# Turning the rectified rows of the expert stage by GpSimd copies and 32x32 VectorE transposes instead of TensorE transposes

**Profiler page.** How to read it: one execution, slowest core, us unless ns; L and a number is a source line. 1 busy time by engine, 2 the same in 40 slices (tenths; PEclk the granted TensorE clock), 3 DMA queues, 4 the chain that set the end, 5 groups by cost and what they waited for, 6 DMA issues and landing times.

```text
span 652.6 us, 12578 instructions
## 1 busy us (share of the span) xinstructions
PE 631.3 (97%) x4110; PEld 490.3 (75%) x4111; DVE 458.3 (70%) x713; ACT 388.9 (60%) x501; POOL 59.6 (9%) x85
## 2 busy tenths in 40 slices
PE   8899989999999999999999999899999999999996
PEld 6677757777776777776668888678878888888884
DVE  6999999998788689775778678564743563355463
ACT  2899768896678686786877472343622342262270
POOL 4100000000300001200001222001010010000101
PEclk9999998999999999999999999989999999999999
DMA  9904365200433000525000732563641371155250
GB/s 267 281 2 157 137 161 194 65 2 1 139 123 128 2 1 9 189 90 170 1 1 8 263 97 89 189 207 120 185 138 48 108 223 45 47 177 161 62 163 6
DMA packets 46248, 72.69 MB, mean 111 GB/s; under 512 B 9299, under 2 KB 19027, under 8 KB 46208
## 3 DMA queue, kind: packets, MB, share of 16 engines
q1 hardware_dynamic: 27568, 56.66, 27.4%
q10 hardware_dynamic: 15600, 6.35, 4.5%
q0 software_dynamic: 3040, 9.13, 3.7%
HBM read 60.87 MB, written 12.16 MB: 112 GB/s over the span
## 4 chain that ended last, share of the span: by engine, by line
PE 57%; DVE 19%; issue 12%; ACT 6%; DMA 2%; ACTq 2%; POOL 1%; DVEq 0%; POOLq 0%
PE PS L788 17%; PE PS L817 16%; PE PS L681 11%; PE PS L626 4%; PE PS L797 2%; DVE qq L1581 2%; DVE ww L1569 2%; DVE qq L1564 2%; ACT ww L1096 2%; PE PS L578 1%; DVE gl L1587 1%; PE PS L562 1%; DMA yg<-by_expert 1%; DVE WL L1436 1%; PE PS L662 1%
## 5 line engine op out<-in xcount | busy, mean ns | idle before, releaser
L681 PE MATMUL PS<-WH,gh 128*128 128x512 f32 x256 | 103.7, 405 | 3.2 <-DVE WL L1436 1.9
L681 PE MATMUL PS<-WH,gl 128*128 128x512 f32 x256 | 100.6, 393 | 0.0
L681 PE MATMUL PS<-WL,gh 128*128 128x512 f32 x256 | 100.5, 392 | 0.0
L1212 ACT ACTIVATE hh<-PS 128x512 fp32r<-128x512 f32 x40 | 22.0, 596 | 87.0 <-PE PS L797 47.4
L1663 DVE TENSOR_TENSOR WL<-raw,WH 128x1024 f32 (+1 forms) x48 | 55.8, 1217 | 15.3 <-ACT WH L1186 15.2
L681 PEld LDWEIGHTS PS<-WH,gh 128*128 128x128 f32 x256 | 48.5, 189 | 21.2 <-issue 8.5
L817 PE MATMUL PS<-WH,hh 128*128 (+1 forms) x160 | 63.0, 394 | 0.1
L1186 ACT ACTIVATE WH<-raw 128x1024 f32 (+1 forms) x48 | 47.6, 1054 | 25.7 <-issue 11.6
L817 PE MATMUL PS<-WH,hl 128*128 (+1 forms) x160 | 62.4, 390 | 0.0
L817 PE MATMUL PS<-WL,hh 128*128 (+1 forms) x160 | 62.3, 389 | 0.0
L681 PEld LDWEIGHTS PS<-WH,gl 128*128 128x128 f32 x256 | 48.5, 189 | 10.7
(11 more groups left out here) (282 smaller groups left out, 1210.7 us busy)
## 6 DMA issues: line engine op xcount, KB each, us to landing
raw<-in_w SPq DMA_DIRECT2D x48, 512.0 KB, 5.2
raw<-in_w_in SPq DMA_DIRECT2D x36, 512.0 KB, 5.0
zy<-by_expert ACTq DMA_DIRECT2D x76, 64.0 KB, 2.9
raw<-in_w_out SPq DMA_DIRECT2D x8, 512.0 KB, 6.4
by_expert<-junk SPq DMA_DIRECT2D x1, 2080.0 KB, 9.8
wr<-in_w_in SPq DMA_DIRECT2D x4, 512.0 KB, 9.9
x_0a<-in_x SPq DMA_DIRECT2D x8, 128.0 KB, 4.5
x_1a<-in_x SPq DMA_DIRECT2D x8, 128.0 KB, 5.7
```

The source lines that it names most:

```text
L681: mm = pe.matmul(PS[:, 2 + t, :], a[:, v % 2, e, t * P:t * P + P], w[:, 8 + p, e * 512:e * 512 + 512], start=(p == 0 and e == 0 and i == 0 ...
```

**Old kernel.**

| | before |
|---|---|
| time, median of 3 runs | 654.71 us (653.77 to 655.85) |
| the profiled execution: time, span | 654.47 us, 652.6 us |
| PE (TensorE matmul) busy | 631.3 us, 97% |
| DVE (VectorE) busy | 458.3 us, 70% |
| ACT (ScalarE) busy | 388.9 us, 60% |
| POOL (GpSimd) busy | 59.6 us, 9% |
| granted TensorE clock, mean | 0.991 of full speed |

**Reference program.**

```python
def _moe2_ref(x, expert_emb, tau, w1, w2):           # x: 2176 x 512
    xn = x / (np.linalg.norm(x, axis=-1, keepdims=True) + 1e-06)
    en = expert_emb / (np.linalg.norm(expert_emb, axis=-1, keepdims=True) + 1e-06)
    logits = xn @ en.T / tau
    expert_idx = np.argmax(logits, axis=1)
    ...                                              # softmax of the logits: probs
    gate_w = probs[np.arange(N), expert_idx]
    for e in range(E):                               # E = 8
        mask = expert_idx == e
        h = np.maximum(x[mask] @ w1[e], 0.0)         # w1[e]: 512 x 1024
        out[mask] = gate_w[mask, None] * (h @ w2[e]) # w2[e]: 1024 x 512
```

**Modification.** The TR calls in the loop are gone. For tiles 2 to 19 (of 0 to 20) GpSimd copies blocks of `hsb` between groups of 32 partitions into `zh` (16 copies of 32x128 for each half of the 1024 columns, the source read with a step of four elements), and VectorE turns `zh` into `ht` by one operation of 32x32 transposes for each half; `h_hi` and `h_lo` read `ht` in SBUF in place of PSUM. The columns are now dealt to the eight chunks with a step of four (`w2_v` and the remaining TR follow). GpSimd's loop copies tile t, then issues the output of tile t-1, and copies the next only when that output has landed. In the flagged bodies the first four weight blocks are split after `relu` and `y_hi` (ScalarE) and after `y_lo` (VectorE), not ahead of them. `PB` in the loop begins with the first half of the columns, when that half is ready.

```diff
--- before.py
+++ after.py
@@ -251,6 +251,9 @@
         zy = put("zy", [P, 4, P])
         yt = put("yt", [P, KT, P])
         gt = put("gt", [P, 2])
+        put = overlay(qq_at)
+        zh = put("zh", [P, 2, 4, 4, 32])
+        ht = put("ht", [P, FT, P])
 
 
         def heads(j):
@@ -339,6 +342,7 @@
         e0_rdy, e1_rdy, e2_rdy = sem("e0_rdy"), sem("e1_rdy"), sem("e2_rdy")
         tb_v, tab_rdy = sem("tb_v"), sem("tab_rdy")
         in_yg, in_zy, in_gt, zy_t = sem("in_yg"), sem("in_zy"), sem("in_gt"), sem("zy_t")
+        zh_rdy, zh_t = [sem("zh_rdy0"), sem("zh_rdy1")], [sem("zh_t0"), sem("zh_t1")]
         ty_t, yh_rdy, yl_rdy, gid_rdy = (sem(n) for n in ("ty_t", "yh_rdy", "yl_rdy", "gid_rdy"))
         p1_mm, hs_rdy, hh_rdy, hl_rdy, tr_t = (sem(n) for n in ("p1_mm", "hs_rdy", "hh_rdy", "hl_rdy", "tr_t"))
         p2_mm, o_rdy, o_out = sem("p2_mm"), sem("o_rdy"), sem("o_out")
@@ -350,7 +354,7 @@
         x_v = x.rearrange("b h (p u t) d -> b u p h (t d)", u=2, p=32)
         w_out_v = w_out.rearrange("(m j p) n -> m p j n", p=P, j=2)
         w1_v = w1.rearrange("e (p k) f -> e p k f", k=KT)
-        w2_v = w2.rearrange("e (m j p) n -> (e m) p j n", p=P, j=2)
+        w2_v = w2.rearrange("e (j p r s) n -> e j r p s n", j=2, r=2, s=2)
         scr_v = scratch.rearrange("(e r) c -> r e c", e=E)
 
         block = ctx.enter_context(nc.Block())
@@ -416,7 +420,7 @@
                     if b < KT:
                         sp.dma_start(raw[:, b % NSTAGE], w1_v[bass.ds(e, 1), :, b].rearrange("o p f -> (o p) f")).then_inc(in_raw[b % NSTAGE], 16)
                     else:
-                        sp.dma_start(raw_v[:, b % NSTAGE], w2_v[bass.ds(e * (BLK - KT) + (b - KT), 1)].rearrange("m p j n -> (m p) j n")).then_inc(in_raw[b % NSTAGE], 16)
+                        sp.dma_start(raw_v[:, b % NSTAGE], w2_v[bass.ds(e, 1), (b - KT) // 2, (b - KT) % 2].rearrange("o p s n -> (o p) s n")).then_inc(in_raw[b % NSTAGE], 16)
 
             sp.wait_ge(e0_rdy, 1)
             expert(sp.value_load(etab[0:1, E_FIRST:E_FIRST + 1], min_val=0, max_val=E - 1), 0)
@@ -510,15 +514,35 @@
             scatter("z")
 
             pool.wait_ge(tab_rdy, 1)
-            tiles = pool.value_load(etab[0:1, E_TILES:E_TILES + 1], min_val=NT, max_val=WT)
-            with pool.Fori(0, tiles) as t:
-                pool.wait_ge(o_rdy, t + 1)
-                pool.wait_ge(oi_rdy, t + 1)
+            less4 = pool.value_load(etab[0:1, E_LESS4:E_LESS4 + 1], min_val=NT - 4, max_val=WT - 4)
+
+            def out_rows(t):
+                pool.wait_ge(o_rdy, at(t, 1, 1))
+                pool.wait_ge(oi_rdy, at(t, 1, 1))
                 pool.sem_inc(begun, 1)
                 g.indirect_dma_start(out=out, out_offset=bass.IndirectOffsetOnAxis(ap=oidx[:, 0:1], axis=0),
                                      in_=osb[:], in_offset=None,
                                      bounds_check=out_end, oob_is_err=False).then_inc(o_out, 16)
-            pool.wait_ge(o_out, 16 * tiles)
+
+            def h_spread(t, j):
+                pool.wait_ge(hs_rdy, at(t, 2, j + 1))
+                pool.wait_ge(zh_t[j], at(t, 1, -2))
+                pool.wait_ge(o_out, at(t, 16, -16))
+                pool.sem_inc(begun, 1)
+                for q in range(4):
+                    for s in range(4):
+                        g.tensor_copy(zh[32 * q:32 * q + 32, j, s], hsb[32 * s:32 * s + 32, 512 * j + P * q:512 * j + P * q + P]
+                                      .rearrange("p (f k) -> p k f", k=4)).then_inc(zh_rdy[j], 1)
+
+            out_rows((0, 0))
+            with pool.Fori(0, less4 + 1) as i:
+                h_spread((i, 2), 0)
+                h_spread((i, 2), 1)
+                pool.wait_ge(zh_rdy[1], at((i, 2), 16, -16))
+                out_rows((i, 1))
+            out_rows((less4, 2))
+            out_rows((less4, 3))
+            pool.wait_ge(o_out, 16 * (less4 + 4))
 
         @block.tensor
         def _(pe):
@@ -794,7 +818,7 @@
                 for j in js:
                     pe.wait_ge(hs_rdy, at(t, 2, j + 1))
                     for m in range(4):
-                        mm = pe.transpose(PS[:, 3 + j, m * P:m * P + P], hsb[:, (4 * j + m) * P:(4 * j + m + 1) * P], ident[:])
+                        mm = pe.transpose(PS[:, 3 + j, m * P:m * P + P], hsb[:, 512 * j + m:512 * j + 512:4], ident[:])
                     mm.then_inc(tr_t, 1)
 
             def PB(t, ms=range(FT), end=False, at_place=None):
@@ -802,7 +826,7 @@
                 early = first(t) or second(t)
                 if first(t):
                     pe.wait_ge(y_ea, len(UNITS))
-                pe.wait_ge(hl_rdy, at(t, 2, 1 if early and ms[-1] < 4 else 2))
+                pe.wait_ge(hl_rdy, at(t, 2, 1 if ms[-1] < 4 else 2))
                 if not early and not end:
                     pe.wait_ge(o_rdy, at(t))
                 if not first(t):
@@ -965,13 +989,12 @@
             with pe.Fori(0, less4) as i:
                 t = (i, 3)
                 here = place(t)
-                TR(after(t, -1))
                 PA(t, at_place=here)
                 prev = place(after(t, -1))
-                PB(after(t, -1), at_place=prev)
+                PB(after(t, -1), range(4), at_place=prev)
+                PB(after(t, -1), range(4, FT), at_place=prev)
             last = (less4, 3)
             here = place(last)
-            TR(after(last, -1))
             PA(last, at_place=here)
             prev = place(after(last, -1))
             PB(after(last, -1), (0, 1), at_place=prev)
@@ -1199,17 +1222,27 @@
 
             def relu(t, j):
                 act.wait_ge(p1_mm, at(t, 2, j + 1))
-                if not first(t):
-                    act.wait_ge(tr_t, at(t, 2))
+                if second(t):
+                    act.wait_ge(tr_t, 2)
+                elif not first(t):
+                    act.wait_ge(tr_t, 4)
+                    act.wait_ge(zh_rdy[j], at(t, 16, -32))
                 a.activation(hsb[:, j * 512:j * 512 + 512], PS[:, j, :], ACT.Relu).then_inc(hs_rdy, 1)
 
             def h_hi(t, j, end=False):
-                act.wait_ge(tr_t, at(t, 2, j + 1))
+                if end:
+                    act.wait_ge(tr_t, 5 + j)
+                elif first(t) or second(t):
+                    act.wait_ge(tr_t, at(t, 2, j + 1))
+                else:
+                    act.wait_ge(zh_t[j], at(t, 1, -1))
                 if second(t) and j == 0:
                     act.wait_ge(pb_half, 1)
                 elif not first(t) and not end:
                     act.wait_ge(p2_mm, at(t))
-                a.activation(hidden(end)[0][:, 4 * j:4 * j + 4, :], PS[:, 3 + j, :].rearrange("p (k m) -> p k m", k=4), ACT.Copy).then_inc(hh_rdy, 1)
+                by_pe = end or first(t) or second(t)
+                h = PS[:, 3 + j, :].rearrange("p (k m) -> p k m", k=4) if by_pe else ht[:, 4 * j:4 * j + 4, :]
+                a.activation(hidden(end)[0][:, 4 * j:4 * j + 4, :], h, ACT.Copy).then_inc(hh_rdy, 1)
 
             t0 = (0, 0)
             left, right = slice(0, 1), slice(1, 2)
@@ -1371,9 +1404,11 @@
             h_hi(t1, 0)
             h_hi(t1, 1)
             y_hi(t2)
+            act.wait_ge(tab_rdy, 2)
+            start = start_of((0, 3))
+            less4 = act.value_load(etab[0:1, E_LESS4:E_LESS4 + 1], min_val=NT - 4, max_val=WT - 4)
             act.wait_ge(tab_rdy, 3)
-            less4 = act.value_load(etab[0:1, E_LESS4:E_LESS4 + 1], min_val=NT - 4, max_val=WT - 4)
-            load_turned((0, 3), start_of((0, 3)))
+            load_turned((0, 3), start)
 
             def body(t, flag):
                 start = start_of(after(t, 2))
@@ -1381,13 +1416,12 @@
                     o = act.value_load(tab[0:1, bass.ds(at(t, 1, T_ORD), 1)], min_val=0, max_val=E - 1)
                     base = act.snap((o + 1) * BLK)
                     slot = act.value_load(tab[0:1, bass.ds(at(t, 1, T_OTHER), 1)], min_val=0, max_val=8)
-                    if not first(t):
-                        act.wait_ge(p1_mm, at(t, 2))
-                    for b in range(KT):
-                        whi(base, b, slot)
                 relu(t, 0)
                 relu(t, 1)
                 y_hi(after(t))
+                if flag:
+                    for b in range(KT):
+                        whi(base, b, slot)
                 load_turned(after(t, 2), start)
                 h_hi(t, 0)
                 h_hi(t, 1)
@@ -1681,8 +1715,15 @@
             def h_lo(t, j, end=False):
                 dve.wait_ge(hh_rdy, at(t, 2, j + 1))
                 hi, lo = hidden(end)
-                v.tensor_tensor(lo[:, 4 * j:4 * j + 4, :], PS[:, 3 + j, :].rearrange("p (k m) -> p k m", k=4),
+                by_pe = end or first(t) or second(t)
+                h = PS[:, 3 + j, :].rearrange("p (k m) -> p k m", k=4) if by_pe else ht[:, 4 * j:4 * j + 4, :]
+                v.tensor_tensor(lo[:, 4 * j:4 * j + 4, :], h,
                                 hi[:, 4 * j:4 * j + 4, :].bitcast(F32), ALU.subtract).then_inc(hl_rdy, 1)
+
```

(9 more changed lines are left out.)

**Effect.** Change in run time: +25.7%.

The changed kernel took 823.1 us (median of 4 runs, 822.14 to 823.7), the one before 654.7 us: the ratio is 1.257, 95% interval 1.2552 to 1.2588. The profiled execution took 822.53 us, its span is 820.8 us. So the change makes the kernel 168 us slower; the prediction had the side right and 143 us too little of it.

What follows compares the result with a forecast made beforehand. TensorE bounds the old loop at 11.77 us a tile; GpSimd's 11.5 us round would pace the new one. -5 us from rounds plus 30 us of waits gave +25 us: 680 us, range 641 to 712.

Steps and rivals of the forecast that it cites:

- GpSimd's round at 11.5 us: Expert stage, per tile: 8 us copies + 2.7 landing + about 0.8 issue and semaphores; 18 x (11.5 - 11.77) = -5 us.
- mutual waiting: Five weight-loading bodies: copies and 40 VectorE operations of 1.2 us (46 us) wait for one another, adding 30 us to GpSimd's rounds.
- a closed round that sets the pace: GpSimd copies a tile, issues the previous output, copies again only after its landing 2.7 us later; GpSimd, not TensorE, paces.
- the size of one copy: GpSimd's 32 copies of 32x128 a tile: 0.22 to 0.28 us each without waits, together 7 to 9 us.
- about 14 us of TensorE's time would come off the path: Expert loop: eight transposes, 0.8 us a tile, leave 18 of 21 tiles, if replacements hide under about 10.95 us a tile.

**Why the direction was right and the size wrong.**

The change takes the eight transposes a tile off TensorE and gives 32 GpSimd copies a tile in their place. The kernel went from 654.7 to 823.1 us because GpSimd, not TensorE, now sets the pace of the expert stage: a plain tile's round on GpSimd takes 19.10 us, 15.27 us of it copies, where TensorE needed 11.77 us a tile. 17 rounds of 7.33 us more are 125 us, tiles that load weights add 34 us, and the start and end of the stage about 10 us.

So the side came out right by another term than the forecast's. It reckoned GpSimd's round at 11.5 us, over the 10.95 us of a TensorE tile without transposes but under the old 11.77 us, so that the round alone would have gained 5 us; its loss of 25 us came whole from 30 us of mutual waiting in the tiles that load weights. Measured, the round alone loses 125 us, and the mutual waiting 25 us.

**That the copies, the wait for the output and some overhead form a closed round that sets the pace** was right. The forecast gave the round 3.5 us beside the copies (landing 2.7, issue and semaphores 0.8); measured were 3.83 us (0.92 to the issue, 0.98 of issue, 1.93 to the next copy). It named one path for this, the landing of the output, and in the changed kernel's plain rounds this is the one that ends last. But a second is only some 0.3 us shorter: VectorE's turn of the copied blocks (`h_turn`), ScalarE's high part and its next rectifier, one behind the other. In the kernel with contiguous copies the round was 15.97 us; with the rectifier moved ahead it was 15.66 us, with no output written 15.73 us, with both 13.03 us.

**The step that failed is the size of one copy.** The forecast took a row of 286 ns for a contiguous copy, expected less where none waits for the one before, gave the read with a step of four elements no cost that it named, and put 0.22 to 0.28 us, 8 us a tile. Measured: 15.27 / 32 = 0.477 us. Three things make it up. The read with a step of four elements takes 395 ns in place of 287 ns; with contiguous reads, and the step put on VectorE, the kernel took 765.96 us, 57 us less. A copy that changes its group of 32 partitions starts 0.08 us later than one that does not, so that such copies stand 0.055 us apart and do not overlap: 16 strided ones alone took 7.19 us, 0.45 us each. And even in plain tiles two copies take 0.75 to 0.77 us, beside two-input operations of VectorE that make low parts (0.76 and 0.89 us): 0.7 us a tile, which is most of the rest to 0.477 us. With 15.27 in place of 8 us, the forecast's own sum gives 15.27 + 3.5 = 18.8 us a round, 18 x (18.8 - 11.77) = 126 us, plus its 30 us for the weight tiles: 811 us. The largest term that is missing in it is one that the forecast did not name: in tiles that load weights the copies also wait for ScalarE, which rectifies late, 15 us in all.

**That VectorE's two-input subtractions hold the copies up** was right, and so was its size. It was read from one copy of 851 ns among three of 502 ns, thin evidence but sound: that copy began at 13.5 us, beside the only two-input operation of VectorE there (13.07 to 13.95 us). The forecast was 30 us; with the 40 subtractions in the loop replaced by one-input transposes the changed kernel took 798.4 us, 25 us less, and the 32 copies of a weight tile took 15.46 us in place of 18.94 us. The copies timed alone show the same: 7.19 us for 16 of them, 11.78 us beside five two-input subtractions (the first five copies took 1.28 to 1.40 us each, as long as a subtraction, the others 0.39 to 0.41 us), 7.23 us beside one-input transposes. This is what the Trainium skill states, page "SBUF — State Buffer", section "SBUF: two separate sides": a VectorE operation with two SBUF inputs and a GpSimd operation that reads SBUF hold a shared pair of ports for a whole instruction, and the other one waits. The trace agrees, with these figures.

**That about 14 us of TensorE's time would come off the path** was right only as a bound. Off the path, TensorE's time is worth nothing: in the loop of the changed kernel it waits 102.4 us for low parts. Where the gain could show, with half of the columns left on TensorE and the others in contiguous copies, plain tiles took 11.40 us in place of 11.77, as 0.8 us for eight transposes says; but tiles that load weights took up to 16.4 us on GpSimd, and the kernel 671.45 us. Freed of the two-input subtractions it still took 658.15 us. Even with contiguous copies, no output written and the rectifier moved, all columns by GpSimd need 13.03 us a tile. So the trade is lost by the copies' own length, not by the waits around them alone.

**The other parts of the change.** The new order of the bodies that load weights has no share in the loss: put alone into the kernel before, it took 653.35 us, ratio 0.9976 (0.9962 to 0.9990). The new order of w2's rows and the second product in two halves were not run alone; that they cost nothing is argued from the sum of the rounds, which leaves no room for them. In the version with half of the columns two costs of a tile that loads weights are left, the subtractions and the rectifier that comes late on ScalarE, and they partly cover each other: with the subtractions replaced, the round of such a tile and the next together fell by only 3.0 us (28.98 to 25.99), and with the rectifier moved ahead not at all (29.02). Both away at once, in this version, was not run, and so it is open whether it could pass the kernel before. Copies that do not wait for the output's landing at all, with the output still written, were not tried either.

**What to carry to other kernels.**

Before work is moved to an engine that seems free, multiply its count by its start-to-start time in just that form (stride, change of partition group, number of instructions), not by the duration of a similar row; 32 small copies at 0.48 us cost 15 us to save 0.8 us of TensorE. An idle engine that enters a loop brings its closed round with it: add up all that must happen between its last instruction of one tile and its first of the next, and compare that with the pace of the bottleneck. Look also for two-input VectorE operations that will run beside copies on GpSimd: timed alone, five of them of 1.29 us let just five copies through.

**What the runs showed of the hardware that was not expected.**

- A GpSimd copy of 32x128, 32x256 and 32x512 float32 takes 287, 393 and 607 ns: about 0.18 us fixed and 0.83 ns an element of a partition. Of 128 partitions instead of 32 it takes 285 ns: more partitions cost nothing, more instructions do.
- A read step of four float32 elements doubles the part per element on GpSimd: (395 - 287) / 128 = 0.84 ns more. The Trainium skill, page "GPSIMD Engine Reference", section "Performance pitfalls for Q7 kernels", says that reads with a step of over 8 bytes cost about one cycle an element more; the runs agree that there is such a cost, but here it is +100% of the part per element, not the page's +50%. On VectorE the same step made the turn of 128x512 take 1.04 us in place of 0.71 us.
- A copy between groups of 32 partitions is no longer itself (287 ns either way), but 16 of them take 5.46 us and 16 within their group 4.17 us.
- ScalarE took 428 ns for the same strided 32x128 copy (beside GpSimd's) and VectorE 257 ns (means of 16): on none of the three engines is it cheap.
- TensorE's granted clock fell to 0.80 to 0.87 in the loop of the changed kernel, after it had been let idle 4.3 us in each plain tile; in the slowed stretches, at the lower level of 1.2 GHz, matmuls start every 0.43 us in place of 0.23 us. It cost little in plain tiles: behind the slow matmuls TensorE still waited 0.95 to 1.74 us for the next low parts. But it uses up part of the slack that a stalled TensorE seems to have.
